# Places released by dispatch rounds, the last dispatch's chain in halves, the fourth output in two halves

## The diff under test

- The region `gB` is laid out by 128 tokens instead of by chunk, so that round r of a dispatch reads place 8 + r alone, and the rounds 0 to 2 of the dispatch of block 5 raise `round_mm`, for which the loads into places 8, 9 and 10 now wait. Place 11 still waits for `u_mm`.
- In the last block, the logits, the fold and the dispatch of the block before are issued one chunk sooner (`ahead`), and the last block's transposes follow each chunk at once.
- Behind the last dispatch the sum and its transpose go to two banks each, of which ScalarE copies one half and VectorE the other. The second transpose with its reduction becomes a product with `fold` of 32 columns for each 128 and a plain copy. Several `keep_busy` counts go from 3 or 4 to 2.
- Output 3, the first of the second half of the columns, puts its two halves into different bank sets, and each half is copied and stored by itself. Outputs 4 and 5 swap bank sets.
- In the first block, two small VectorE operations move behind the first g.

The diff without most of its context and without the declarations of semaphores:

```diff
+HALVED = ROUNDS
...
-LAST_SLOTS = (0, 1, 2, 3, 14, 15, 16, 17, 18, 19, 2, 3, 0, 1, 2, 3)
-LAST_TURNED = 4
+LAST_SLOTS = (0, 1, 2, 3, 9, 17, 10, 18, 11, 19, 2, 3, 0, 1, 2, 3)
+LAST_TURNED = 4 * UT * 2
...
+def ahead(b, k):
+    return k - 1 if b == LAST else k
...
-        gB = at("gB", R + 8 * HALF_W, [128, NCH, TMAX])
-        gB_short = at("gB_short", R + 8 * HALF_W, [128, NCH, TOKS[0]])
+        gB = at("gB", R + 8 * HALF_W, [128, TMAX // UT, NCH, UT])
...
+        gB_last = gT_flat[:, LAST_TURNED:].rearrange("p (r k t) -> p r k t", k=NCH, t=UT)
...
-        def gb_of(b, k):
-            if b == LAST:
-                return gT_short[:, LAST_TURNED + k, :]
-            return (gB_short if b == 0 else gB)[:, k, :]
+        def gb_units(b):
+            return gB_last if b == LAST else gB
+        def by_units(ap):
+            return ap.rearrange("p (r t) -> p r t", t=UT)
...
-            rows, cols = slice(32 * i, 32 * i + 32), slice(32 * j, 32 * j + 32)
-            if b == LAST:
-                return gT_short[rows, LAST_TURNED:LAST_TURNED + NCH, cols]
-            return (gB_short if b == 0 else gB)[rows, :, cols]
+            return gb_units(b)[32 * i:32 * i + 32, j // 4, :, j % 4 * 32:j % 4 * 32 + 32]
...
+                if b == LAST - 1 and r < rounds - 1:
+                    last.then_inc(round_mm, 1)
...
-                if k == 2:
+                if k == ahead(b, 2):
...
-                if k == DISPATCH_STEP:
+                if k == ahead(b, DISPATCH_STEP):
...
-                    if k == 1:
-                        pe_logits(pe, b - 1, 2)
-                        pe_logits(pe, b - 1, 3)
-                    elif b < LAST:
-                        pe_logits(pe, b, 0)
-                        pe_logits(pe, b, 1)
+                if k == ahead(b, 1):
+                    pe_logits(pe, b - 1, 2)
+                    pe_logits(pe, b - 1, 3)
+                if k == 9 and b < LAST:
+                    pe_logits(pe, b, 0)
+                    pe_logits(pe, b, 1)
...
-                if k == 2:
+                if k == ahead(b, 2):
...
-        def dve_sums(dve, u):
+        def dve_sum(dve, u):
+            dve.wait_ge(exp_done, u + 1)
+            nc.vector.tensor_reduce(rsum[:, u % SB, :], sc_u(u), AX.X, ALU.add).then_inc(rsum_done, 1)
+        def dve_inverse(dve, u):
...
-            dve.wait_ge(exp_done, u + 1)
-            nc.vector.tensor_reduce(rsum[:, i, :], sc_u(u), AX.X, ALU.add).then_inc(rsum_done, 1)
...
+        def dve_sums(dve, u):
+            dve_sum(dve, u)
+            dve_inverse(dve, u)
...
-            nc.vector.transpose(gb_of(b, k), gt_of(b, k)).then_inc(gb_done, 1)
+            nc.vector.transpose(gb_units(b)[:, 0:UNITS[b], k, :], by_units(gt_of(b, k))).then_inc(gb_done, 1)
...
-                    dve_sums(dve, 2)
+                    dve_sum(dve, 2)
...
+                if k == 0:
+                    dve_inverse(dve, 2)
...
-                if k == 3:
+                if k == ahead(b, 3):
...
-                if k == 1:
+                if k == ahead(b, 1):
...
-                if k == 2:
+                if k == ahead(b, 2):
...
-                for turned in TURNED.get(k, (k,)):
+                for turned in (k,) if b == LAST else TURNED.get(k, (k,)):
...
-        places += [(14, h_mm, NCH * LAST + 4)] + [(i, u_mm, NB - 1) for i in (8, 9, 10, 11)]
+        places += [(14, h_mm, NCH * LAST + 4)] + [(8 + r, round_mm, r + 1) for r in range(3)] + [(11, u_mm, NB - 1)]
...
+        uf_ps, uT_ps = (pt_ps, h_ps[1]), (s_ps, ex_ps)
...
-        def out_ps(r):
-            return out_sets[1 if r > ROUNDS and (r - ROUNDS) % 2 else 0]
+        def out_ps(r, g):
+            return out_sets[g if r == HALVED else 1 if r > HALVED and (r - HALVED) % 2 == 0 else 0]
+        def copies(rounds):
+            return 2 * rounds + (2 if rounds > HALVED else 0)
+        def parts_of(r):
+            if r == HALVED:
+                return ((r + 1, slice(0, 1)), (r + 2, slice(1, 2)))
+            return ((r + 1 if r < HALVED else r + 2, slice(0, 2)),)
...
-            before = r if r <= ROUNDS else r - 1
-            if before:
-                pe.wait_ge(out_act, 2 * before)
-                pe.wait_ge(out_dve, 2 * before)
+            copied = copies(r) - (2 if r == HALVED + 1 else 0)
+            if r > HALVED + 1:
+                copied = copies(r - 1)
+            if copied:
+                pe.wait_ge(out_act, copied)
+                pe.wait_ge(out_dve, copied)
...
-                    last = nc.tensor.matmul(out_ps(r)[j][:, gg * 256:(gg + 1) * 256], cT_parts[G // 4][32 * j:32 * j + 32, 128 * (G % 4):128 * (G % 4) + 128],
+                    last = nc.tensor.matmul(out_ps(r, gg)[j][:, gg * 256:(gg + 1) * 256], cT_parts[G // 4][32 * j:32 * j + 32, 128 * (G % 4):128 * (G % 4) + 128],
...
+                if r == HALVED and gg == 0:
+                    last.then_inc(out_mm, 1)
...
             for r in range(2 * ROUNDS):
-                sp.wait_ge(out_act, 2 * (r + 1))
-                sp.wait_ge(out_dve, 2 * (r + 1))
-                sp.dma_start(out[r], out_u[r][:]).then_inc(stored, 16)
-            sp.wait_ge(stored, 16 * 2 * ROUNDS)
+                if r == HALVED:
+                    sp.wait_ge(out_act, copies(r) + 2)
+                    sp.wait_ge(out_dve, copies(r) + 2)
+                    sp.dma_start(out[r, :, 0:HALF_W // 2], out_u[r][:, 0:HALF_W // 2]).then_inc(stored, 16)
+                sp.wait_ge(out_act, copies(r + 1))
+                sp.wait_ge(out_dve, copies(r + 1))
+                done = HALF_W // 2 if r == HALVED else 0
+                sp.dma_start(out[r, :, done:HALF_W], out_u[r][:, done:HALF_W]).then_inc(stored, 16)
+            sp.wait_ge(stored, 16 * (2 * ROUNDS + 1))
...
-            nc.scalar.copy(uf[:], pt_ps[:]).then_inc(uf_cp, 1)
+            nc.scalar.copy(uf[:, 0:256], uf_ps[0][:, 0:256]).then_inc(uf_act, 1)
...
-            nc.scalar.copy(uT, s_ps[:]).then_inc(uT_done, 1)
+            nc.scalar.copy(uT[:, 0:256], uT_ps[0][:, 0:256]).then_inc(uT_act, 1)
...
             for r in range(2 * ROUNDS):
-                act.wait_ge(out_mm, r + 1)
-                for j in (0, 1):
-                    nc.scalar.copy(out_view(r)[:, :, j, :], out_pair(out_ps(r)[j])).then_inc(out_act, 1)
+                for products, g in parts_of(r):
+                    act.wait_ge(out_mm, products)
+                    for j in (0, 1):
+                        nc.scalar.copy(out_view(r)[:, g, j, :], out_pair(out_ps(r, g.start)[j])[:, g, :]).then_inc(out_act, 1)
...
+            dve.wait_ge(uf_mm, 1)
+            nc.vector.tensor_copy(uf[:, 256:512], uf_ps[1][:, 0:256]).then_inc(uf_dve, 1)
+            dve.wait_ge(uT_tr, 1)
+            nc.vector.tensor_copy(uT[:, 256:512], uT_ps[1][:, 0:256]).then_inc(uT_dve, 1)
...
-            nc.vector.tensor_reduce(siT.rearrange("p (k s) -> p k s", k=KC),
-                                    s_ps[:].rearrange("p (k j s) -> p k s j", k=KC, j=4), AX.X, ALU.add).then_inc(siT_done, 1)
+            nc.vector.tensor_copy(siT, s_ps[:, 0:KC * SLOTS]).then_inc(siT_done, 1)
...
                 for r in range(ROUNDS * h, ROUNDS * (h + 1)):
-                    dve.wait_ge(out_mm, r + 1)
-                    for j in (2, 3):
-                        nc.vector.tensor_copy(out_view(r)[:, :, j, :], out_pair(out_ps(r)[j])).then_inc(out_dve, 1)
+                    for products, g in parts_of(r):
+                        dve.wait_ge(out_mm, products)
+                        for j in (2, 3):
+                            nc.vector.tensor_copy(out_view(r)[:, g, j, :], out_pair(out_ps(r, g.start)[j])[:, g, :]).then_inc(out_dve, 1)
...
-            for i in range(4):
-                nc.tensor.matmul(pt_ps[32 * i:32 * i + 32, :], foldd, acc[:, i, :], start=True, stop=False)
+            for half in range(2):
+                for i in range(4):
+                    nc.tensor.matmul(uf_ps[half][32 * i:32 * i + 32, 0:256], foldd, acc[:, i, 256 * half:256 * half + 256],
+                                     start=True, stop=False)
...
-            for i in range(4):
-                last = nc.tensor.matmul(pt_ps[32 * i:32 * i + 32, :], fold[:, 0:SLOTS], last_u[:, i, :], start=False, stop=True)
+            for half in range(2):
+                for i in range(4):
+                    last = nc.tensor.matmul(uf_ps[half][32 * i:32 * i + 32, 0:256], fold[:, 0:SLOTS],
+                                            last_u[:, i, 256 * half:256 * half + 256], start=False, stop=True)
...
-            keep_busy(3, h_ps[0])
-            pe.wait_ge(uf_cp, 1)
+            keep_busy(2, h_ps[0])
             for g in range(4):
-                last = nc.tensor.transpose(s_ps[:, g * 128:(g + 1) * 128], uf[:, g * 128:(g + 1) * 128], ident[:])
+                pe.wait_ge((uf_act, uf_dve)[g // 2], 1)
+                last = nc.tensor.transpose(uT_ps[g // 2][:, g % 2 * 128:g % 2 * 128 + 128], uf[:, g * 128:(g + 1) * 128], ident[:])
...
-            keep_busy(3, h_ps[0])
```

(17 more changed lines are left out.)

## What the kernel has to compute

```python
# attention: q, k, v (4, 8, 768, 64); chunks of 32 queries see 16 keys left, their own, 8 right, 8 memory keys
x = attn_out.transpose(0, 2, 1, 3).reshape(3072, 512)
h = x @ w_in                                  # 512 x 2048
x = (h * (1.0 / (1.0 + np.exp(-h)))) @ w_out  # 2048 x 512
logits = x @ phi                              # 3072 x 32
d = np.exp(logits - logits.max(0)); d /= d.sum(0, keepdims=True) + 1e-9
slot_input = (d.T @ x).reshape(8, 4, 512)     # dispatch: over all 3072 tokens
for e in range(8):
    slot_out[e] = np.maximum(slot_input[e] @ w1[e], 0.0) @ w2[e]   # 512 x 1024, 1024 x 512
c = np.exp(logits - logits.max(1, keepdims=True)); c /= c.sum(1, keepdims=True) + 1e-9
return c @ slot_out.reshape(32, 512)
```

## Baseline

| | before |
|---|---|
| median of 3 runs | 458.53 us (458.42 to 459.98) |
| the profiled execution, its own time | 459.14 us |
| its span in the trace | 456.1 us, mean granted clock 0.992 |
| TensorE busy | 440.6 us, 97% |
| VectorE, ScalarE, GpSimd busy | 273.1, 138.9, 47.0 us |
| DMA over 360 to 457 us | 37.73 MB, mean 389 GB/s |
| VectorE's 32x32 transposes into gB, 128x512, 80 of them | 54.1 us, 696 ns each |
| stores: issue of the first and the last | 438.3 and 449.5 us |
| one store, issue to landing | 3.9 to 6.8 us, median 5.7 us |

### Its profile

One profiled execution on the slowest core, in us unless ns is written; L12 is line 12 of the kernel. 1 busy time (PEld: TensorE's weight loads), 2 busy tenths in 40 slices (PEclk: granted clock), 3 DMA queues, 4 the chain that ended last, 5 costly groups with the idle time before them and its releaser, 6 DMA issues.

```text
span 456.1 us, 12221 instructions
## 1 busy us (share of the span) xinstructions
PE 440.6 (97%) x5420; PEld 329.0 (72%) x5420; DVE 273.1 (60%) x528; ACT 138.9 (30%) x257; POOL 47.0 (10%) x45
## 2 busy tenths in 40 slices
PE   5899999999999999999999999999999999999992
PEld 4797877878776778768787777887678779643561
DVE  6676836848477656487584785654663547551143
ACT  3665433233421423223234314233122112210022
POOL 2675100101001001010010010010000000010000
PEclk9999999999999999999999999999999999999996
DMA  7999333023050140330321402326200569999998
GB/s 277 407 412 408 119 146 137 1 93 116 11 200 3 30 180 0 100 113 1 118 92 56 155 1 74 114 92 256 115 1 0 195 258 422 422 420 420 418 410 359
DMA packets 14819, 81.57 MB, mean 179 GB/s; under 512 B 1584, under 2 KB 1712, under 8 KB 8880
## 3 DMA queue, kind: packets, MB, share of 16 engines
q1 hardware_dynamic: 14768, 80.81, 45.5%
HBM read 74.51 MB, written 6.29 MB: 177 GB/s over the span
## 4 chain that ended last, share of the span: by engine, by line
PE 94%; DVE 3%; DMA 1%; issue 1%; ACT 0%; DVEq 0%
PE h_ps L345 59%; PE lpu_ps L362 5%; PE lpu_ps L393 4%; PE sx_ps L298 4%; PE o_ps L329 3%; PE pt_ps L313 2%; PE sx_ps L393 2%; PE pt_ps L329 2%; PE sx_ps L794 2%; PE h_ps L1111 2%; PE lpu_ps L794 2%; PE h_ps L829 1%; DMA qk_sb<-qk 1%; PE o_ps L1091 1%; PE lpu_ps L403 1%; PE pt_ps L1111 1%
## 5 line engine op out<-in xcount | busy, mean ns | idle before, releaser
L345 PE MATMUL h_ps<-x_odd,w_pair 128*128 128x512 f32 x576 | 137.6, 394 | 0.0
L623 DVE SCALAR_TENSOR_TENSOR gT<-gT,h_ps 128x512 f32<-128x512 f32 (+1 forms) x112 | 67.7, 605 | 107.0 <-ACT gT L478 106.5
L345 PEld LDWEIGHTS h_ps<-x_odd,w_pair 128*128 128x128 f32 x576 | 106.4, 188 | 29.4 <-issue 5.9
L478 ACT ACTIVATE gT<-h_ps 128x512 f32<-128x512 f32 (+1 forms) x112 | 60.1, 537 | 213.9 <-PE h_ps L345 209.5
L345 PE MATMUL h_ps<-x_even,w_pair 128*128 128x512 f32 x384 | 92.3, 395 | 0.0
L345 PEld LDWEIGHTS h_ps<-x_even,w_pair 128*128 128x128 f32 x384 | 70.7, 188 | 19.6 <-issue 5.0
L634 DVE STREAM_TRANSPOSE gB<-gT 128x512 f32<-128x512 f32 x80 | 54.1, 696 | 0.8
L345 PE MATMUL h_ps<-x_short,w_pair 128*128 128x256 f32 x384 | 50.8, 287 | 0.4 <-DVE gT L623 0.4
L345 PEld LDWEIGHTS h_ps<-x_short,w_pair 128*128 128x128 f32 x384 | 47.3, 191 | 4.5 <-issue 2.7
L602 POOL TENSOR_TENSOR sc<-sc,row_stats 128x512 f32<-128x512 f32 x23 | 24.0, 1045 | 249.6 <-DVE row_stats L598 249.6
L488 ACT COPY pt<-pt_ps 64x512 f32<-64x512 f32 x45 | 25.9, 576 | 1.7 <-PE pt_ps L313 1.0
(11 more groups left out here) (194 smaller groups left out, 396.2 us busy)
## 6 DMA issues: line engine op xcount, KB each, us to landing
unit<-w SPq DMA_DIRECT2D x30, 1024.0 KB, 11.5
qk_sb<-qk SPq DMA_DIRECT2D x24, 640.0 KB, 5.7
v_sb<-v SPq DMA_DIRECT2D x24, 512.0 KB, 4.9
out<-unit SPq DMA_DIRECT2D x6, 1024.0 KB, 5.7
w_stage<-w_in SPq DMA_DIRECT2D x4, 1024.0 KB, 9.9
unit<-w_outT SPq DMA_DIRECT2D x4, 1024.0 KB, 14.5
unit<-w_out SPq DMA_DIRECT2D x4, 1024.0 KB, 6.0
unit_gT<-w SPq DMA_DIRECT2D x1, 1024.0 KB, 8.8
```

What stands on the lines that cost most here:

```text
L345: last = nc.tensor.matmul(h_ps[k % 2][:, 0:TOKS[b]], w_pair[:, k // 2, w, kc, k % 2 * 128:k % 2 * 128 + 128], x[:, lo, kc, 0:TOKS[b]], sta ...
L478: nc.scalar.activation(gt_of(b, k), h_ps[k % 2][:, 0:TOKS[b]], ACT.Tanh, scale=0.5).then_inc(tanh_done, 1)
L623: nc.vector.scalar_tensor_tensor(out=gt_of(b, k), in0=gt_of(b, k), scalar=1.0, in1=h_ps[k % 2][:, 0:TOKS[b]], op0=ALU.add, op1=ALU.mult).t ...
```

## Forecast, written ahead of the run

DMA transfers and TensorE's chain together bound the end; TensorE's 2.55 us (0.5, 0.4, 0.6, 1.05), less than DMA's 3.6 us, decides. 458.5 - 2.6 = 455.9 us, range 454.8 to 457.2 us, 8 times in 10.

## Timing with the edit

New time over old: 0.9968, so close to no change.

| | before | after |
|---|---|---|
| median of 16 runs each, same chip | 458.42 us (458.09 to 460.0) | 457.49 us (455.77 to 458.02) |
| ratio | | 0.9968, 95% interval 0.9958 to 0.9977 |
| the profiled execution, its own time | 459.14 us | 458.02 us |
| its span, mean granted clock | 456.1 us, 0.992 | 455.9 us, 0.993 |
| TensorE, VectorE, ScalarE busy | 440.6, 273.1, 138.9 us | 440.3, 274.1, 138.6 us |

The kernel became 0.3% faster, by the ratio 1.5 us (1.0 to 1.9); the two medians differ by 0.9 us. Four of the 16 runs before took 459.4 to 460.0 us and lie apart from the other twelve at 458.1 to 458.5 us; why was not traced, and a median hardly sees them. The forecast was 2.6 us. The two profiled spans differ by only 0.2 us; the profiled execution after is the longest of its 16. The spans of the 16 runs after lie at 455.2 to 455.9 us in 13 runs and at 453.7, 454.0 and 454.5 us in three.

The account below looks back on a forecast made before the run.

Parts of the forecast that it names:

- The earlier loads: DMA side around the last dispatch: dispatching one step earlier and releasing places round by round fills 2.9 of 3.5 us lost.
- TensorE's chain up to the fourth output: From the last dispatch to the fourth output: shorter copies, fold and fillers were to save 1.5 us.
- Copies by halves: Between the last dispatch and first expert: one filler of about 0.25 us goes in each of two places, 0.5 us.
- Smaller fillers around the last slot output: Fillers of 0.87 and 0.89 us shrink, as the copies they cover need 0.5 us each: 0.6 us saved.
- the fold as a product: Behind the last dispatch: a product and plain copy of 128 columns replace the 0.70 us reduction, saving 0.4 us.
- places that the forecast put at 0.1 us: First-block changes, counted at 0.1 us.
- The fourth output by halves: Fourth output: first half out sooner by about 0.5 us of matmuls and 0.55 us of copies, 1.05 us.
- Behind the first part of the fourth store lie 3 MB, the same 7.5 us as before: Kernel's end: the transfers remaining from the fourth store's first part were to take an unchanged 7.5 us.
- The mechanism feared for the other side: Last block's earlier logits delay VectorE's chunks; new-layout transposes run 5 per cent slower in all blocks: 460.5 us; slower: 0.04.

## Review

### Why the gain was a little over half of the forecast

The forecast was 2.6 us, from 458.5 to 455.9 us, with 457.2 us as the upper bound. Measured were 1.5 us by the ratio of 0.9968 (0.9958 to 0.9977), and a median of 457.49 us, 0.9 us below the median before. That median lies 0.3 us beyond the bound; the ratio on the 458.53 us from which the forecast started gives 457.1 us, just inside it. The direction held, and so did the idea that the loads and TensorE's chain have to come forward together up to the fourth store; the step from there to the end did not. **The main cause of what was measured** is that the start of the fourth store, the last thing that holds up the DMA engines, comes 1.86 us sooner (first packets at 445.85 instead of 447.71 us, with the earlier loads out of its way), and that in the profiled execution 1.2 us of this is lost again at the very end, because a read of TensorE's instructions falls between the stores and makes one of the 16 DMA engines late.

1. **The earlier loads: right in size.** The forecast took 2.9 us out of the 3.5 us that the DMA engines lost around the dispatch. The slices from 366 to 376 us now lose 0.7 us, so 2.8 us were saved. That was forecast to be more than the other side needs, and it was: fewer than half of the engines are busy for 0.92 us ahead of the fourth store. In a kernel without the late engine, the dispatch back at its old step and the four loads waiting for its end again cost 3.2 us (459.69 against 456.45 us); up to 1.9 us of it can be a wait of TensorE for VectorE that this edit brought along, but the transfers ran without a hole to the end. So the earlier loads are needed. TensorE's side was not undone as a whole, so that it is needed too rests on the hole that the changed kernel still has ahead of the fourth store.

2. **TensorE's chain up to the fourth output: 0.97 us instead of 1.5 us.** Copies by halves were to bring 0.5 us and brought 0.4 us (from the end of the last dispatch to the product with `w_out`, 4.52 to 4.13 us). Smaller fillers around the last slot output were to bring 0.6 us and brought 0.43 us (2.19 to 1.76 us). The step that was wrong in sign is the fold as a product: it was to bring 0.4 us, and its stretch grew by 0.16 us (2.32 to 2.48 us). The forecast priced the saved reduction, 0.70 us of VectorE against 0.53 us of fillers that now cover a shorter copy, but gave no price to the four products with 32 columns. They take 1.08 us against 0.67 us for the four transposes. The copy behind them ends at 407.01 us (0.29 us from 406.72), and the fillers run on to 407.21 us, so 0.2 us of them covered nothing. About 0.3 us came from places that the forecast put at 0.1 us, 0.24 us of it ahead of the end of the last dispatch; that they make up for part of the misses is luck.

3. **The fourth output by halves: 0.88 us instead of 1.05 us.** From its first product to the end of the copies that its first store waits for took 2.44 us before and 1.55 us after. With the fourth output whole again, in a kernel with extra instructions at the start, the time rose by 0.57 us (461.32 to 461.89 us, with ratios whose intervals overlap). Less than 0.88 us would fit the trace: with halves most DMA engines run dry once more, for 0.25 us at 448.55 us.

4. **"Behind the first part of the fourth store lie 3 MB, the same 7.5 us as before": wrong, and this is the largest miss.** From the first packet to the middle landing of the last store it is 8.3 us after against 7.9 us before, and to the last landing 9.6 us against 8.0 us. So 7.5 us was too short for the kernel before already, and it did not stay the same. Of the 1.3 us between the middle and the last landing after, 1.24 us belong to one of 16 engines. A 16 KB read of instructions, 445.93 to 447.40 us, takes one engine just when these stores begin, while 15 packets of the stores run beside it, and the stores end when the last engine does. In the kernel before, that read came behind the end. Issued with 28 fewer rows of TensorE instructions, at the same busy time of the fillers, the changed kernel has no such read behind 438.24 us, all 16 engines land within 0.2 us, and it takes 456.45 us instead of 457.49, with the span at 454.2 instead of 455.9 us (ratios to the kernel before 0.9951, 0.9934 to 0.9967, and 0.9968, 0.9958 to 0.9977: 0.8 us apart by these, with intervals that just overlap). With 16 fewer rows the read only came later, at 446.99 us, and in that trace an engine was late from there on, by 1.44 us at the end. This kernel's ratio is 0.9948 (0.9928 to 0.9968) all the same, so the late engine is shown in the traces, and what it costs in the mean of all runs is not settled. With extra instructions in the kernel before, which has no half stores, an engine was 0.67 us late at the end too. So neither the half stores nor the earlier loads are needed for it.

The sum of the trace is then: 1.86 us from the earlier start, less 0.38 us up to the middle landing, less 1.23 us for the late engine, 0.25 us in all, which is the difference of the spans (456.1 and 455.9 us). That execution is the longest of the 16; their medians differ by 0.9 us. Three of the 16 have spans of 453.7 to 454.5 us, as the kernel with 28 fewer rows has (454.2 to 455.0 us). That no engine was late in those three is likely but was not traced. What exactly decides when the read is made is open as well: the number of TensorE rows alone does not order the kernels, since the kernel before has 5420 matmul rows and no read between the stores, and the changed one has one both with its 5428 rows and with 5412.

The mechanism feared for the other side did not show. The 128x512 transposes into the new layout take 703 ns in the middle against 704 ns before, and the logits one step sooner made TensorE wait for nothing.

### What to carry to other kernels

Where a kernel ends in stores that keep all DMA engines full, the end is that of the slowest of 16 engines, and here a read of instructions in those last microseconds left one engine 1.24 us behind; the same read ahead of a hole of 1.2 us left it 0.01 us behind. So look at the DMA share in the last two microseconds: 0.06 is one engine alone. When fillers can be issued wider, the same busy time needs fewer instructions, which here moved one read of instructions out of the stores (457.49 to 456.45 us, by the ratios 0.8 us, with intervals that just overlap); and before a transpose and a reduction are replaced by a product, price the product by a row of the same weight shape, not by its few columns.

### What the runs showed of the hardware that was not expected

- A read of 16 KB of instructions among the stores holds up one DMA engine: in the changed kernel the last landing of the next store came 1.13 us behind the one before it, with 16 rows of TensorE less 1.67 us in the second store behind the read's start. A packet of 8 KB of a store takes 309 ns. The Trainium skill, "Runtime: NRT & Kernel Launch", section "Instruction fetch mechanics", says that instructions are refilled in blocks of 16 KiB, 256 instructions, over a DMA queue that the sequencer drives itself. The traces agree: 16,384 bytes each, and 43 reads for 10,856 rows of TensorE, which are 42.4 blocks of 256. It calls the cost of such a boundary mostly hidden; here the late engine lands 1.24 us behind the others at the end of the kernel, and the measurement decides.
- Twenty tiny products in place of one filler at the start, 0.55 us of TensorE's time in a stretch where it waited anyway, came with about 4 us more in both kernels: in the changed one TensorE stood for 1.12 and 2.07 us in the first block while the DMA engines were full with loads (share 1.05 and 1.03), and the granted clock of the slice behind the longer wait was 0.50, the 1.2 GHz level. The waits end 1.3 and 1.45 us after a read of instructions has ended (26.00 and 34.24 us); that TensorE waited for these is inferred from this, as no row names what it waited for.
- Four fp32 products with 128x128 weights and 32 columns took 1.08 us, four fp32 transposes of 128 columns 0.67 us.
